# Attention steps of a fused attention and mixture-of-experts kernel taken two at a time

## What was changed

From step 18 on, steps go in pairs. One "row" handles a pair: after `hidden` the transposes of both steps (into the two halves of `sc_even`, no longer `turned`), then `down`, then the scores of the next pair, then the values of this pair (into one bank, `turned`). There are 20 rows (the first at iteration 1 holds steps 16 and 17 in their own way) in place of 40; in group 0 at iterations 1, 3, 6, 8, 11, 13, in group 1 at every second, in group 2 at every third iteration. Since `sc_even` now holds scores and transposes in turn, scores of a pair wait for the copy of the transposes before them. The work on the other engines goes by pairs too (one reciprocal, one normalization, one copy out of PSUM, one high and one low part for two steps). The routing products stand at listed iterations, all of them iterations without a row. `STAR_AT`, the start of loading the first expert's weights, stays iteration 47, its index copies move to 49.

```diff
+LONE = FIRST + 2
+ROWS = [1, 3, 6, 8, 11, 13, *range(FB - 1, 2 * FB - 1, 2), *range(2 * FB - 1, 3 * FB, 3)]
+TURN_OF = {at: FIRST + n for n, at in enumerate(ROWS)}
+SCORE_OF = {at: FIRST + n + 1 for n, at in enumerate(ROWS[:-1])}
+TAIL_OF = {18: (0, 0), 20: (0, 1), 22: (0, 2), 24: (0, 4), 26: (0, 6), 30: (0, 9), 32: (0, 11),
+           35: (1, 0), 36: (1, 1), 38: (1, 2), 39: (1, 3), 41: (1, 4), 44: (1, 6), 47: (1, 9), 48: (1, 11)}
+TAIL_OF.update({2 * FB + TAIL_AT + n: (2, n) for n in range(TAIL_END)})
+LATE_OF = {22: (0, 3)}
+NEXT_OF = {25: (0, [4]), 27: (0, [5, 7]), 29: (0, [8]), 30: (0, [9]), 31: (0, [10]),
+           41: (1, [4]), 42: (1, [5]), 44: (1, [7]), 45: (1, [8]), 46: (1, [12]), 47: (1, [9, 10])}
...
     def turn_bank(s):
-        return y_bank[0] if early(s) and s % 2 else turned
+        if s < LONE:
+            return y_bank[0] if s % 2 else turned
+        return sc_even[:, s % 2, :]
...
+        def score_pair(u):
+            first, second = steps_of(u)
+            pe.wait_ge(max_ready, first)
+            if u > FIRST + 1:
+                pe.wait_ge(pt_ready, rows_to(first - 2))
+            scores(first)
+            scores(second)
...
         for i in range(NI):
-            if i in SCORE_OF:
-                if tail_slot(i - 1):
-                    tail_taken(*tail_slot(i - 1))
-                scores(SCORE_OF[i])
-            if i in TURN_OF and i != 1:
-                turn(TURN_OF[i])
-            if i == 2:
-                values(TURN_OF[i])
             hidden(i)
-            if i == 0:
+            if i == 1:
                 turn(FIRST)
-            if i in TURN_OF and i != 2:
-                values(TURN_OF[i])
+                score_pair(FIRST + 1)
+                turn(FIRST + 1)
+            elif i in TURN_OF:
...
+                for s in steps_of(TURN_OF[i]):
+                    turn(s)
...
-            if tail_slot(i):
-                if i in SCORE_OF:
-                    scores_taken(pe, SCORE_OF[i])
-                tail(*tail_slot(i))
+            if i in TAIL_OF:
+                pe.wait_ge(max_ready, scored(i) + 1)
+                tail(*TAIL_OF[i])
             if i >= LAG:
                 down(i - LAG)
+            if i in LATE_OF:
+                tail(*LATE_OF[i])
+            if i in SCORE_OF and i > 1:
+                score_pair(SCORE_OF[i])
+            if i in TURN_OF:
+                for s in steps_of(TURN_OF[i]):
+                    values(s)
```

ScalarE and VectorE, each in its own order of an iteration (cut):

```diff
+        def pair_out(u):
+            s = steps_of(u)[0]
+            act.wait_ge(pt_psum, rows_to(s))
+            act.wait_ge(o_ready, u)
...
+            nc.scalar.copy(prob_t[0:w, :, 0:2 * n].rearrange("p m j q -> p m (j q)"),
+                           sc_even[0:w, :, 0:2 * n * QT]).then_inc(pt_ready, 1)
...
+            if after_row(i):
+                g_high(i - 1)
+                x_high(TURN_OF[i - 1])
+            if i - 1 in SCORE_OF:
+                for s in steps_of(SCORE_OF[i - 1]):
+                    exponent(s)
+            if i != 1:
+                magnitude(i)
...
             numerator(i)
+            if i in TURN_OF and i > 1:
+                pair_out(TURN_OF[i])
+            if i >= 1 and not after_row(i):
                 g_high(i - 1)
...
+        def normalize_pair(u):
...
+            p = prob[0:QT, m:m + 2].rearrange("p m h k -> p (m h) k")[:, :, 0:n]
+            tt(p, p, flat(row_inv, u).unsqueeze(2).broadcast_to([QT, 4, n]), ALU.mult).then_inc(p_ready, 1)
...
             if i >= 1:
                 refine(i - 1)
                 quotient(i - 1)
...
+            if i - 1 in SCORE_OF and i > 2:
+                for s in steps_of(SCORE_OF[i - 1]):
+                    row_max(s)
+            if after_row(i):
+                x_low(TURN_OF[i - 1])
+            if i in TAIL_OF:
+                tail_out(*TAIL_OF[i])
+            if i - 1 in SCORE_OF:
+                pair_inverse(SCORE_OF[i - 1])
+                normalize_pair(SCORE_OF[i - 1])
...
             numerator(i)
```

More of the change, by code:

```diff
@@ L46 @@
 SPLIT_FIRST = 14
-SPLIT_ORDER = [*range(SPLIT_FIRST), *range(FB, FB + 6), FB - 2, *range(FB + 6, FB + 10), FB - 1, *range(FB + 10, W_CHUNKS)]
+SPLIT_ORDER = [*range(SPLIT_FIRST), *range(FB, FB + 5), FB - 2, *range(FB + 5, FB + 9), FB - 1, *range(FB + 9, W_CHUNKS)]
 SPLIT_LATE = {5: FB - 2, 9: FB - 1}
@@ L65 @@
 WARM = (4, 1)
[L67 to L74, removed]
+LONE = FIRST + 2
+ROWS = [1, 3, 6, 8, 11, 13, *range(FB - 1, 2 * FB - 1, 2), *range(2 * FB - 1, 3 * FB, 3)]
+TURN_OF = {at: FIRST + n for n, at in enumerate(ROWS)}
+SCORE_OF = {at: FIRST + n + 1 for n, at in enumerate(ROWS[:-1])}
+UNITS = FIRST + (NS - FIRST) // 2
 TAIL_AT = FB + LAG
 TAIL_END = 13
-STAR_AT = (GROUPS - 1) * FB + TAIL_AT + TAIL_END
+TAIL_OF = {18: (0, 0), 20: (0, 1), 22: (0, 2), 24: (0, 4), 26: (0, 6), 30: (0, 9), 32: (0, 11),
[4 more added lines that the diff above has]
+           41: (1, [4]), 42: (1, [5]), 44: (1, [7]), 45: (1, [8]), 46: (1, [12]), 47: (1, [9, 10])}
+NEXT_OF.update({2 * FB + TAIL_AT + n: (2, [n]) for n in range(TAIL_END)})
+OUT_AT = {TAIL_AT + g * FB: g for g in range(ALL - 1)}
+STAR_AT = 3 * FB - 1
+STAR_ROWS_AT = 3 * FB + 1
 SW = 2 * KD
@@ L95, in early, with unit_of, steps_of, units_to @@
     return s < FIRST
-def tail_slot(i):
-    g, n = divmod(i - TAIL_AT, FB)
-    return (g, n) if 0 <= g < ALL - 1 and n < TAIL_END else None
+def unit_of(s):
+    return s if s < FIRST else FIRST + (s - FIRST) // 2
+def steps_of(u):
+    return [u] if u < FIRST else [2 * u - FIRST, 2 * u - FIRST + 1]
+def units_to(s):
+    return unit_of(s) + 1
+def rows_to(s):
+    return s + 1 if s < LONE else unit_of(s) + 2
+def scored(i):
+    return steps_of(FIRST + sum(at < i for at in SCORE_OF))[-1]
+def after_row(i):
+    return i - 1 in TURN_OF
 def program(nc, ah, wh, ab, w_gate, w1, w2, out):
@@ L260, in program, with score_of @@
     y_bank = [nc.alloc_psum_tensor(f"y{j}", [P, 512], fp32) for j in range(GTILES)]
-    def score_bank(s):
-        return sc_odd if early(s) and s % 2 else sc_even
+    def score_of(s, h, n):
+        bank = sc_odd if early(s) and s % 2 else sc_even
+        at = 0 if early(s) else s % 2 * KP
+        return bank[0:QT, h, at:at + n]
     def turn_bank(s):
-        return y_bank[0] if early(s) and s % 2 else turned
+        if s < LONE:
+            return y_bank[0] if s % 2 else turned
+        return sc_even[:, s % 2, :]
     def out_bank(s):
@@ L325, in star_bank, with x_rows @@
         return (sc_odd[:, 0, :], turned[:], y_bank[2][:])[j]
-    def x_bank(s):
-        return out_bank(s)[:, 2 * P:2 * P + QT] if early(s) else out_bank(s)[:, 0:QT]
-    def x_cols(s):
+    def x_rows(u):
+        s = steps_of(u)[0]
         b, t, r = tile_of(s)
-        return slice(NEW[t], QT), slice(Q0[t] + NEW[t], Q0[t] + QT)
+        new = slice(NEW[t], QT)
+        cols = slice(Q0[t] + NEW[t], Q0[t] + QT)
+        if early(u):
+            return out_bank(s)[:, 2 * P:2 * P + QT].unsqueeze(1), slice(r, r + 1), new, cols
+        return turned[:, 0:2 * QT].rearrange("p (r q) -> p r q", r=2), slice(r, r + 2), new, cols
     def sem(name):
@@ L484, in values, with next_inputs @@
             if s >= V_SLOTS:
-                sp.wait_ge(o_ready, s - V_SLOTS + 1)
+                sp.wait_ge(o_ready, units_to(s - V_SLOTS))
             n = len(chunks_of(s)) * P
             sp.dma_start(vs[:, s % V_SLOTS, 0:n], ah[s][:, QK:QK + n]).then_inc(v_in[s % V_SLOTS], 16)
[L490 to L494, removed]
+        def next_inputs(u):
+            for s in steps_of(u):
+                if s + 2 < NS:
+                    values(s + 2)
+            for s in steps_of(u):
+                if s + QK_SLOTS < NS:
+                    queries_keys(s + QK_SLOTS)
         def weight_chunk(n):
@@ L535, in _ @@
         for s in range(FIRST - 1):
-            if s + 8 <= FIRST + QK_SLOTS:
+            if s + 8 < FIRST + QK_SLOTS:
                 queries_keys(s + 8)
@@ L541, in _ @@
         for i in range(NI):
+            if i == 0:
+                values(FIRST + 3)
+                queries_keys(FIRST + QK_SLOTS)
+                queries_keys(FIRST + QK_SLOTS + 1)
             if i in SCORE_OF:
@@ L555, in _ @@
             if i == STAR_AT:
-                sp.wait_ge(o_ready, NS)
+                sp.wait_ge(o_ready, UNITS)
                 sp.wait_ge(star_ready, 1)
@@ L562, in _ @@
                     star_weights(first, c)
-            if tail_slot(i) and tail_slot(i)[1] == 0:
-                store_group(tail_slot(i)[0])
+            if i in OUT_AT:
+                store_group(OUT_AT[i])
             if i in STAR_LOW_AT:
@@ L710, in _ @@
         for i in range(NI):
+            if i >= 2 and after_row(i):
+                g_low(i - 1)
             denominator(i)
-            if i >= 1:
+            if i == 1:
+                weight_low(FB)
+            if i >= 1 and not (i >= 2 and after_row(i)):
                 g_low(i - 1)
-            if i < FB:
-                weight_low(FB + i)
+            if 2 <= i <= FB:
```

(173 more changed lines are left out.)

15 lines of the change are left out of this document (4 added, 11 removed).

## The computation

```python
# 1: attention, 2 batches x 8 heads x 768 positions x 64, 4 sink keys and a window of 128
scores = scale * q @ k.T ; masked ; softmax ; a @ v              # -> x [1536, 512]
# 2: rational unit
h = x @ w_in                                                     # w_in [512, 2048]
P = a0 + a1*h + a2*h*h + a3*h*h*h
Q = 1 + |b0|*|h| + |b1|*h*h
x2 = (P / (Q + 1e-6)) @ w_out                                    # w_out [2048, 512]
# 3: top-1 mixture of 8 experts, capacity 384
logits = x2 @ w_gate ; e = argmax ; gate = softmax(logits)[e]
out[i] = gate[i] * (relu(x2[i] @ w1[e]) @ w2[e])                 # [1536, 512]
```

## The kernel as it stood

| | |
|---|---|
| median of 3 runs | 438.67 us (438.65 to 446.59) |
| profiled execution | 439.39 us, its span 437.6 us |
| TensorE busy | 424.8 us, 97% of the span |
| TensorE weight loads | 341.7 us, 78% (beside the products) |
| VectorE busy | 346.3 us, 79% |
| ScalarE busy | 286.2 us, 65% |
| GpSimd busy | 263.6 us, 60% |
| chain that ended last | TensorE 82%, VectorE 8%, issue 3%, GpSimd 2%, ScalarE 2% |

### One profiled run, no edit

One profiled execution on the slowest core, in us unless ns is written; L12 is line 12 of the kernel. 1 busy time (PEld: TensorE's weight loads), 2 busy tenths in 40 slices (PEclk: granted clock), 3 DMA queues, 4 the chain that ended last, 5 costly groups with the idle time before them and its releaser, 6 DMA issues.

```text
span 437.6 us, 8452 instructions
## 1 busy us (share of the span) xinstructions
PE 424.8 (97%) x2690; PEld 341.7 (78%) x2691; DVE 346.3 (79%) x996; ACT 286.2 (65%) x740; POOL 263.6 (60%) x297
## 2 busy tenths in 40 slices
PE   8998999999999999999999999999999999999994
PEld 5666878777887777777777787877888888879873
DVE  3777987997887979899878869999877789863454
ACT  6997776777766766767777766656586576663300
POOL 6996678787876534544554534554589766468301
PEclk9999899999999999999999999999999999999999
DMA  7994235932123111112212212000163100003001
GB/s 217 355 311 137 66 98 163 326 98 67 48 63 113 51 60 48 40 57 60 59 40 91 57 32 71 12 1 1 49 207 132 48 23 3 1 25 122 0 25 50
DMA packets 30077, 37.52 MB, mean 86 GB/s; under 512 B 3536, under 2 KB 21968, under 8 KB 30032
## 3 DMA queue, kind: packets, MB, share of 16 engines
q1 hardware_dynamic: 29552, 35.39, 25.3%
q0 software_dynamic: 480, 1.57, 1.1%
HBM read 29.87 MB, written 7.08 MB: 84 GB/s over the span
## 4 chain that ended last, share of the span: by engine, by line
PE 82%; DVE 8%; issue 3%; POOL 2%; ACT 2%; SPq 1%; DMA 1%; POOLq 0%; DVEq 0%
PE sc_odd L789 30%; PE y L789 29%; PE sc_even L789 11%; PE turned L789 6%; PE turned L828 5%; PE sc_even L895 1%; DMA qk_spare<-ah 1%; DVE h_num L1459 1%; DVE h_num L1457 1%; DVE prob L1413 1%; DVE h_num L1449 1%; PE y L828 1%; DVE sc_odd L1443 1%; DVE h_den L1440 1%; ACT h_num L1215 1%
## 5 line engine op out<-in xcount | busy, mean ns | idle before, releaser
L668 POOL TENSOR_SCALAR h_den<-h_inv,coef 128x384 f32<-128x384 f32 x64 | 48.5, 758 | 128.2 <-ACT h_inv L1208 127.8
L789 PE MATMUL sc_odd<-x_hi,w_hi 128*128 128x384 f32 x256 | 90.9, 355 | 0.3 <-issue 0.3
L789 PE MATMUL sc_odd<-x_hi,w_lo 128*128 128x384 f32 x256 | 86.6, 338 | 0.0
L789 PE MATMUL sc_odd<-x_lo,w_hi 128*128 128x384 f32 x256 | 86.4, 337 | 0.0
L789 PE MATMUL y<-w_hi,g_hi 128*128 128x512 f32 x192 | 80.0, 417 | 0.9 <-POOL g_lo L676 0.9
L789 PE MATMUL y<-w_lo,g_hi 128*128 128x512 f32 x192 | 75.4, 393 | 0.0
L789 PE MATMUL y<-w_hi,g_lo 128*128 128x512 f32 x192 | 75.3, 392 | 0.0
L671 POOL TENSOR_TENSOR h_den<-h_den,h_inv 128x384 f32<-128x384 f32 x64 | 68.4, 1068 | 5.3
L676 POOL TENSOR_TENSOR g_lo<-h_num,g_hi 128x384 fp32r<-128x384 f32 x64 | 65.7, 1026 | 4.2 <-ACT g_hi L1225 4.2
L1197 ACT ACTIVATE h_inv<-h_den,coef 128x384 f32<-128x384 f32 x64 | 39.5, 616 | 42.1 <-POOL h_den L671 41.7
L1147 ACT ACTIVATE prob<-prob,neg_max 112x244 f32<-112x244 f32 (+1 forms) x112 | 53.1, 478 | 15.0 <-DVE neg_max L1392 14.9
(11 more groups left out here) (242 smaller groups left out, 821.5 us busy)
## 6 DMA issues: line engine op xcount, KB each, us to landing
qk<-ah SPq DMA_DIRECT2D x40, 178.0 KB, 2.4
stage<-wh SPq DMA_DIRECT2D x26, 256.0 KB, 3.4
vs<-ah SPq DMA_DIRECT2D x48, 128.0 KB, 2.8
sw<-w SPq DMA_DIRECT2D x16, 256.0 KB, 2.7
result<-zeros SPq DMA_DIRECT2D x1, 3072.0 KB, 13.7
x_dram<-x2s SPq DMA_DIRECT2D x12, 256.0 KB, 2.3
spare<-wh SPq DMA_DIRECT2D x6, 256.0 KB, 4.5
qk_spare<-ah SPq DMA_DIRECT2D x8, 178.0 KB, 4.3
```

Of the source, the lines that this page charges most:

```text
L668: nc.gpsimd.tensor_scalar(h_den[:, s], u, coef[:, AB + 1:AB + 2], coef[:, AB:AB + 1], ALU.mult, ALU.add).then_inc(lin_ready, 1)
L789: return nc.tensor.matmul(dst, lhsT, rhs, start=start, stop=stop)
```

## On the chip

Run time went up by 4.8%.

The changed kernel takes 460.21 us (459.53 to 468.55), the kernel before 438.66 us beside it: ratio 1.0481, 95% interval 1.0458 to 1.0504, 21.5 us slower. One of the four executions of each kernel (468.55 and 446.59 us) fell in a slower state of the chip and is left out of the ratio. The profiled execution has a span of 458.6 us.

The account below looks back on a forecast made before the run. TensorE was taken to bound the kernel; 32 fewer interruptions save 5.9 us, giving 432.8 us, new waits add 2 to 3 us, fewer instructions give a little back: 435.2 us predicted, range 432.0 to 440.5.

Parts of the forecast that it names:

- What bounds the kernel: Where the change acts, between 228 and 312 us, TensorE bounds the kernel: busy 83.22 of 84 us, VectorE 73.14.
- The 87% for VectorE: In group 1, a row in every second iteration, VectorE was already 87% busy, so one iteration's lag gives no slack.
- The gain on TensorE: Interruptions of the long products outside the last group fall from about 88 to 56: 32 x 0.185 = 5.9 us saved.
- the term for new waits: Two steps' VectorE work behind a row and the transposes' copy make TensorE wait 2 to 3 us, mostly group 1 and first iterations.
- The strongest way to the other side: Transposes' copy 1 us late at group 1 rows, group 0 weight loads colliding: 446 us or more; slower by over 2%: 0.06.

## Looking back

### Why the prediction was wrong

The main cause of the measured 21.5 us: the softmax of two attention steps now lies in one iteration, in one serial chain with the rational function of the block, through engines that each work in the order the program gives them, and TensorE waits for that chain. From the first to the last block of w_in TensorE's busy time fell by 6.9 us (345.4 to 338.5) and its idle time rose by 27.1 us (3.8 to 31.0), which makes 20.2 us. With almost all of the pairs' softmax left out, every engine's order and TensorE's products untouched, this stretch took 342.3 us instead of 369.4 (before the change: 349.3); with half of it left out 354.8 us. So the new order alone is not the cause; that the order together with the amount of work is, follows from these runs, but a kernel with the grouped products and a spread softmax was not built. Below, a row is the group of small attention products of one iteration, and a pair is the two attention steps that share a row.

- **What bounds the kernel** was read as TensorE, busy 83.2 of 84 us. True before the change, and the wrong thing to rest the sum on: afterwards TensorE, VectorE, ScalarE and GpSimd are busy 91, 72, 60 and 60% of the span and none of them is the limit. The 87% for VectorE, put down to group 1, was read from a stretch that lies in group 2; group 1's own is 86.6% (85.25 of 98.44 us), so that slip changes nothing.
- **The gain on TensorE** was put at 32 interruptions of 0.185 us, 5.9 us. The direction was right, and the traces of groups 0 to 2 do show 32 fewer runs of small products between the long ones (86 and 54); the size was less than half of what came. With the pairs' softmax nearly left out TensorE's busy time in the stretch was 332.3 us, 13.1 us less than before. Undisturbed, the two iterations of a pair take 11.29 us instead of 12.12, 0.83 us less, where the edges alone had been counted (0.37 us per pair): the scores of two steps in a row take 1.01 us instead of 2 x 0.60 and their values 0.92 instead of 2 x 0.53 us. For 19 pairs this would be 15.8 us; routing, which now stands alone, may be what takes the rest back, but was not measured apart. In the changed kernel itself the gain is 6.9 us, since more of it ran at half clock. That 6.9 is near 5.9 is luck.
- **The failed step is the term for new waits.** The prediction named the mechanism, two steps' work on the other engines in an iteration where TensorE has only 4.2 us, and put it at 2 to 3 us because VectorE was "87% busy" and one iteration of lag was used up. It measured 27.1 us: TensorE's idle time rose from 3.2 to 28.6 us in the first three groups and by 1.7 us in the last. A busy share measures work, and this is latency: exponents 2.0 us, magnitude 0.4, denominator 1.7 + 1.0, logarithm and exponential 1.1, refinement and quotient 1.8, the next block's numerator 1.1, refinement and quotient 1.8: 10.9 us before hand-offs and routing, and 13.9 us in the traced pair that had routing on VectorE too, against some 11.3 us of TensorE's work. Before, in group 1 with one step's softmax in each iteration of 6.06 us, TensorE did not wait at all. The amount of softmax is not the whole of it: with half of it left out, so one step's in the iteration behind a row, TensorE still stood idle for 18.4 us.
- **The strongest way to the other side** was a late copy of the transposes, 1 us at each row. It is a real wait, but it came once at 1.5 us (scores at 226.44, the copy ends at 226.34) and twice at 0.2 us. Most waits were for split weights (9.7 us), maxima (9.6), the quotient (3.2) and the normalization (2.9). Those names are not the cause: with the weight splits put back to their old order the kernel still took 460.2 us, and the wait went over to the quotient.
- **Part of the loss is the normalization, and GpSimd held by it.** VectorE's normalization of a pair is one instruction of 1.2 us, and GpSimd's first operation of the denominator, begun beside it, takes 1.69 us instead of 0.67. Over its 64 runs this operation has a mean of 892 ns, 758 ns before, against 665 ns where it runs alone: 14.5 us lost in place of 6.0, and now in the path. Shortening the normalization alone shortened the stretch by 9.3 us, the instruction's own time and the freed GpSimd together.
- **The clock is at most a quarter of it.** Between the first and the last block TensorE had half of the full clock (1.2 in place of 2.4 GHz) for 13.6 us, against 3.4 us before. At half clock long products take 0.63 instead of 0.40 us, so the 10.2 us more cost at most 5.1 us, by estimate. It may be less where TensorE waits anyway: of four executions of the kernel with the splits put back, two with a mean granted clock of 0.991 took 459.7 us and two with 0.975 took 460.7 and 461.5 us, so about 15 us more at half clock went with 1.0 to 1.8 us. Each of the three stretches at half clock began in or just behind a wait of TensorE (1.93, 2.12 and 3.85 us).
- **Two other orders did not mend it.** Taking the magnitude of the new block before the exponents gave 476.3 us, taking the maxima before the quotient 485.9 us, both 479.2 us. With the magnitude first ScalarE stands waiting for the end of the block (75.3 us in all, against 15.9) and the exponents come later; with the maxima first VectorE stands waiting for the scores (11.5 us against 4.6) and the quotient comes later. A schedule that would spread the second step's softmax over the following iteration was not tried.

The Trainium skill ("SBUF — State Buffer", two separate sides) says that VectorE and GpSimd share a port pair as an exclusive lock, which a VectorE instruction with two SBUF inputs also takes against a GpSimd operation that reads SBUF, so that the later one fully blocks. This trace agrees nearly: the normalization has two such inputs and runs from 193.41 to 194.59 us, and the GpSimd operation begun at 193.44 ends at 195.13, 0.54 us after it; the same operation without such a neighbour took 0.67 us, so all but 0.13 us of it came after the normalization.

### What to carry to other kernels

Before grouping side work to save interruptions of the bounding engine, write down the longest serial path of one period over all engines, with each engine's order, and compare it with that engine's time per period after the grouping; busy shares do not show it. Here grouping doubled the lump in the path and at the same time shortened the iteration that has to hide it (4.3 us of TensorE's work instead of 6.06). When waits appear under many names, shorten the suspected work without changing the order: if the time follows the amount of work, neither the order alone nor the named producer is the cause.

### What the runs showed of the hardware

GpSimd's elementwise operation took 1.69 us instead of 0.67 when it began beside a VectorE product of two SBUF tensors. VectorE and GpSimd in the changed kernel, and GpSimd in the next iteration, where it has no such neighbour (start, us):

```profile
193.41 1.18 DVE L1502 TENSOR_TENSOR prob<-prob,row_inv 112x976 f32<-112x976 f32 x1
```

```profile
193.44 1.69 POOL L704 TENSOR_SCALAR h_den<-h_inv,coef 128x384 f32<-128x384 f32 x1 [1.56 <-ACT h_inv L1277]
...
197.91 0.67 POOL L704 TENSOR_SCALAR h_den<-h_inv,coef 128x384 f32<-128x384 f32 x1 [1.69 <-ACT h_inv L1277]
```

Small fp32 products were cheaper in a longer run: eight products of scores occupied TensorE for 1.01 us, two runs of four 2 x 0.60 = 1.20 us, beside what the edges to the long products cost (about 0.37 us for the two interruptions of one step).
